# Attention: the order of key transposes, key-value products and phase sums on TensorE

**Profiler page.** How to read it: one execution, slowest core, us unless ns; L and a number is a source line. 1 busy time by engine, 2 the same in 40 slices (tenths; PEclk the granted TensorE clock), 3 DMA queues, 4 the chain that set the end, 5 groups by cost and what they waited for, 6 DMA issues and landing times.

```text
span 971.7 us, 17966 instructions
## 1 busy us (share of the span) xinstructions
PE 915.8 (94%) x6799; PEld 812.2 (84%) x6799; DVE 454.1 (47%) x712; ACT 410.5 (42%) x625; POOL 388.1 (40%) x230
## 2 busy tenths in 40 slices
PE   1789999989999999999999999999999999999996
PEld 1578988878898668988899989998988889898986
DVE  4979999999874412447522222222313130313130
ACT  5888988778572422232222232321322131213121
POOL 6648565765744247716527726700010101010101
PEclk9999999999999999999999999999999999999998
DMA  9714552552392375435244436120100101000000
GB/s 236 141 42 90 101 107 59 123 116 59 94 281 91 120 252 189 147 106 172 71 151 148 155 107 205 42 59 17 42 25 27 40 3 63 0 33 1 33 1 33
DMA packets 160151, 91.81 MB, mean 94 GB/s; under 512 B 128576, under 2 KB 152896, under 8 KB 160064
## 3 DMA queue, kind: packets, MB, share of 16 engines
q1 hardware_dynamic: 146336, 66.42, 25.6%
q10 hardware_dynamic: 10656, 14.69, 4.8%
q0 software_dynamic: 3072, 9.49, 2.5%
HBM read 71.77 MB, written 18.81 MB: 93 GB/s over the span
## 4 chain that ended last, share of the span: by engine, by line
PE 76%; DVE 12%; ACT 4%; issue 4%; POOL 2%; SPq 0%; DMA 0%; ACTq 0%; DVEq 0%; POOLq 0%
PE psum L1995 20%; PE psum L1949 12%; PE psum L1927 12%; PE psum L2007 10%; PE psum L427 7%; PE psum L1763 3%; PE psum L1830 3%; PE psum L1789 3%; DVE wfold_half L1613 2%; PE psum L1781 1%; DVE arena L1290 1%; PE psum L1800 1%; PE psum L1747 1%; DVE arena L1213 1%; PE psum L1697 1%
## 5 line engine op out<-in xcount | busy, mean ns | idle before, releaser
L1995 PE MATMUL psum<-x2t,ring 128*128 128x512 f32 x864 | 197.5, 390 | 0.7 <-DVE arena L1597 0.7
L1995 PEld LDWEIGHTS psum<-x2t,ring 128*128 128x128 f32 x864 | 161.9, 188 | 34.5 <-DVE arena L1597 1.0
L427 PE MATMUL psum<-arena 128*128 128x128 f32 x925 | 126.1, 278 | 30.5 <-DVE arena L1213 19.8
L834 POOL DMA_INDIRECT out_dram<-arena x24 | 23.1, 962 | 316.2 <-ACT arena L1191 316.2
L427 PEld LDWEIGHTS psum<-arena 128*128 128x128 f32 x925 | 106.7, 142 | 44.1 <-POOL arena L663 19.6
L1927 PE MATMUL psum<-ring,f_xt 128*128 x558 | 135.7, 396 | 3.2 <-DVE f_xt L1603 3.0
L1949 PE MATMUL psum<-ring,f_ht 128*128 x744 | 137.0, 338 | 0.0
L1949 PEld LDWEIGHTS psum<-ring,f_ht 128*128 128x128 f32 x744 | 128.2, 188 | 0.2
L1651 DVE TENSOR_TENSOR ab_f<-psum,a_sb 128x512 f32<-128x512 f32 x48 | 33.2, 692 | 201.5 <-ACT a_sb L1181 201.5
L1927 PEld LDWEIGHTS psum<-ring,f_xt 128*128 128x128 f32 x558 | 102.6, 188 | 25.0 <-issue 4.3
L2007 PE MATMUL psum<-wfold_half,ab 128*128 128x384 f32 x576 | 102.8, 336 | 0.0
(11 more groups left out here) (178 smaller groups left out, 1375.4 us busy)
## 6 DMA issues: line engine op xcount, KB each, us to landing
stage<-in_moe_w_dram SPq DMA_DIRECT2D x16, 1536.0 KB, 7.5
y_dense<-arena ACTq DMA_DIRECT2D x31, 194.0 KB, 2.5
arena<-x_by_expert ACTq DMA_DIRECT2D x28, 194.0 KB, 2.4
arena<-in_a_re_dram SPq DMA_DIRECT2D x24, 192.0 KB, 3.8
arena<-in_a_im_dram SPq DMA_DIRECT2D x24, 192.0 KB, 4.0
arena<-in_q_dram SPq DMA_DIRECT2D x24, 192.0 KB, 2.7
arena<-in_k_dram SPq DMA_DIRECT2D x24, 192.0 KB, 3.6
arena<-in_v_dram SPq DMA_DIRECT2D x24, 192.0 KB, 3.9
```

The costliest lines, as they stand in the source:

```text
L427: return nc.tensor.transpose(psum[:, bank, c0:c0 + P], src, ident)
L1995: last = mm(psum[:, bank, :], m_half[m][x][:, kc, j * P:(j + 1) * P], x2t[y][:, kc, :], start=(kc == 0 and x + y == 0), stop=(kc == KC - 1 ...
```

**Timings so far.**

- time, median of 3 runs: 968.16 us (966.84 to 968.67)
- span of the profiled execution: 971.7 us
- TensorE busy: 915.8 us, 94%
- VectorE busy: 454.1 us, 47%
- ScalarE busy: 410.5 us, 42%
- GpSimd busy: 388.1 us, 40%
- TensorE busy in 400 to 971 us: 560.45 us of 571

**Computes.**

```python
mag = np.sqrt(a_re * a_re + a_im * a_im)
scale = np.minimum(mag, 0.999) / (mag + 1e-06)
a_re_n, a_im_n = (a_re * scale, a_im * scale)
for t in range(S):
    ar, ai = (a_re_n[:, :, t, :, None], a_im_n[:, :, t, :, None])
    new_re = ar * S_re - ai * S_im
    new_im = ar * S_im + ai * S_re
    kv = np.einsum('bhd,bhe->bhde', k[:, :, t], v[:, :, t])
    S_re, S_im = (new_re + kv, new_im)
    y[:, :, t] = np.einsum('bhd,bhde->bhe', q[:, :, t], S_re)
...
expert_idx = np.argmax(logits, axis=1)      # one expert for each of 3072 rows
ye = np.maximum(xe @ w1[e], 0.0) @ w2[e]
...
h = (x @ w1) * (x @ w2) @ w3
return (h @ w_out)
```

**Modification.** In ScalarE's stream the copies of the transposed keys of chunk k-1 move within step k from behind the copy of its outputs to the step's top, ahead of the rows out. In TensorE's stream their transposes move from the end of step k to its top, as the first work of the step. The key-values move from behind the scores of the following step to directly ahead of the outputs of their own chunk. All phases of a step now stand behind the decay columns, ahead of key-values and outputs. The waits follow: the inputs of chunk k wait for the copies of all earlier chunks' transposed keys, the transposes wait for one chunk less of weighed inputs, and key-values wait for their values to be loaded.

```diff
--- before.py
+++ after.py
@@ -981,6 +981,8 @@
                 m, p = n + 1, n + 2
                 if k and prepared(k - 1):
                     whole_turns(*divmod(prepared(k - 1)[-1], K))
+                if k and (k - 1) % C < C - 1:
+                    key_rows(k - 1)
                 if k >= 2:
                     rows_out(k - 2)
                 if i == 0:
@@ -1013,8 +1015,6 @@
                     upper_first(0)
                 if 1 <= k <= K * U:
                     rows_t(k - 1)
-                    if (k - 1) % C < C - 1:
-                        key_rows(k - 1)
                 if k == 0:
                     ratio_check(1)
                 if i == 0 and n < U:
@@ -1706,8 +1706,7 @@
                     pe.wait_ge(scan_done, K)
                 if k0:
                     pe.wait_ge(kt_done, k0)
-                if k0 >= 2:
-                    pe.wait_ge(ktt_copied, 2 * states_before(k0 - 1))
+                    pe.wait_ge(ktt_copied, 2 * states_before(k0))
                 for g in range(HP):
                     last = tr(K_BANK, g * P, pair_rows(kp, i, g))
                 last.then_inc(k_done, 1)
@@ -1719,8 +1718,8 @@
 
             def key_rows(k0):
                 u, i = divmod(k0, K)
-                pe.wait_ge(qm_done, min(K * U, k0 + 2))
-                pe.wait_ge(kt_done, min(K * U, k0 + 2))
+                pe.wait_ge(qm_done, k0 + 1)
+                pe.wait_ge(kt_done, k0 + 1)
                 n = states_before(k0)
                 for x in range(2):
                     if n:
@@ -1732,12 +1731,14 @@
             def key_values(k0):
                 u, i = divmod(k0, K)
                 n = states_before(k0)
+                if i == 0:
+                    pe.wait_ge(v_loaded[u % 2], 16 * K * (u // 2 + 1))
                 pe.wait_ge(ktt_copied, 2 * n + 2)
                 if n:
                     pe.wait_ge(state_done, n)
-                if k0 >= PICKED and (k0 - PICKED) % C == 0:
-                    pe.wait_ge(slot_chain, 2 * ((k0 - PICKED) // C) + 1)
-                if k0 == K * U - 3:
+                if k0 >= PICKED + 1 and (k0 - PICKED - 1) % C == 0:
+                    pe.wait_ge(slot_chain, 2 * ((k0 - PICKED - 1) // C) + 1)
+                if k0 == K * U - 2:
                     pe.wait_ge(bad_ready, 1)
                 for g in range(HP):
                     for x in range(2):
@@ -1833,26 +1834,23 @@
 
             def step(k):
                 n, i = divmod(k, K)
+                if k and (k - 1) % C < C - 1:
+                    key_rows(k - 1)
                 if k >= 2:
                     rows_t(k - 2)
                 if 1 <= k <= K * U:
                     scores(k - 1)
-                if k >= 2 and (k - 2) % C < C - 1:
-                    key_values(k - 2)
                 if 0 < k < K * U:
                     inputs_t(n, i)
                 for a in prepared(k):
                     decay_cols(*divmod(a, K))
-                    if a != prepared(k)[-1]:
-                        phases(*divmod(a, K))
+                    phases(*divmod(a, K))
                 if 1 <= k <= K * U:
+                    if (k - 1) % C < C - 1:
+                        key_values(k - 1)
                     outputs(k - 1)
                     if k >= PICKED + 1 and (k - PICKED - 1) % C == 0:
                         rank_rows((k - PICKED - 1) // C, rank_done, hot_done)
-                    if (k - 1) % C < C - 1:
-                        key_rows(k - 1)
-                for a in prepared(k)[-1:]:
-                    phases(*divmod(a, K))
                 if k == K * U - 2:
                     pe.wait_ge(okay_done, 1)
                     mm(psum[:, RANK_BANK, OKAY_COL:OKAY_COL + 1], ones, okay, start=True, stop=True).then_inc(okay_sum, 1)
```

**Estimate beforehand.** TensorE and VectorE were taken to bound the kernel together; 5.5 + 2.5 + 2.4 - 5 = +5.4 us, less 1 us for stalls on VectorE-bound steps, gave 972.5 us, range 965 to 979.

**Outcome.** Change in run time: +4.0%.

The changed kernel takes 1005.98 us (median of 4 runs, 1004.22 to 1010.42) against 968.33 us: a ratio of 1.0396, with a 95% interval of 1.0379 to 1.0413. It is 37.65 us slower. (The first three of the four runs of the kernel before gave the 968.16 of its table.)

The account below looks back on a forecast made before the run.

Parts of the forecast that it names:

- which gives the mask about 2 us more room: In a full step, decay and phase blocks between scores and outputs were to give the mask about 2 us more.
- The state's wait: Steps 20 to 23: key-values wait for the state VectorE writes behind the mask, about 1.5 us each, 5.5 us in all.
- The copies' waits: Where a third step ends, inputs wait for ScalarE's transposed-key copies: 1.1 us, twice or three times, 2.5 us.
- The rows wait for the copy of the outputs: Where a batch ends, no key transposes cover the outputs' copy: 0.8 us, three times, 2.4 us.
- The gain in the middle steps: Looser mask and query waits in the middle steps give back perhaps 5 us of the 12.
- The strongest case for the other side: VectorE pulls middle steps down to TensorE's work; some 10 us of waits go, about 964 us; faster by over 0.2%: 0.27.
- the prediction's own net of 4.4: Whole kernel: costs 5.5 + 2.5 + 2.4, gain 5, less 1 us for stalls on steps bound by VectorE.

**Why the prediction was wrong.**

It said 972.5 us, 4 us slower, with a range of 965 to 979. The direction was right; the time is 1005.98, far outside.

**The main cause, which the prediction did not have.** A third of the phase sums read an arctangent that ScalarE makes in that very step, behind an exponential, a square and a table load. Moved ahead of key-values and outputs, these phases make TensorE stand still for it in each of six steps, 3.1 to 4.0 us each: 25.0 us before the phases against 2.9 in the kernel before. Three runs show that it is this wait. With only those phases put back at the end of the step the kernel took 980.54 us, with all of them put back 981.12, and with TensorE's order as changed but ScalarE making the arctangent first, 984.22. The move of the phases alone, on the kernel before, cost 21.7 us. The step that failed is the one that counted the moved phases as pure gain, "which gives the mask about 2 us more room". It asked what the block now covers, and not what the block itself waits for. The timeline of the kernel before would have told: there the arctangent ended at 137.8 for phases that began at 140.1. Take out the 3.8 us of outputs and key transposes ahead of them (136.25 to 140.07), and the phases come 1.5 us before it. That forecasts the wait and not its size: with the move of the phases alone five of the six waits were 3.0 to 3.2 us, and in the whole change, where ScalarE also makes the key copies, 1.1 us, ahead of it, up to 4.0.

**The wait costs more than it lasts.** Each of the six is followed by a stretch of 4.5 us at a mean granted clock of 0.50 to 0.65, so part or all of it at the lower of the two levels, 1.2 GHz instead of 2.4. The phases and key-values of one such step, from 155.28 to the start of the outputs at 158.87, took 3.6 us; in the kernel before, at a granted clock of 1.00, such phases took 0.9 us (starts 140.07 to 140.97) and the key-values 1.07 (133.73 to 134.80). That is 1.6 us on top of the 4.0 of this one. Over the whole run TensorE's busy time rose by 4.6 us for the same matmuls. The Trainium skill, "TensorE: Matmul & The Clock Gate", in "What's actually happening", says that the throttled state is the default and that activity releases it. The trace agrees: the granted clock was 1.00 in 145.0 to 151.2, ahead of the idle stretch, and 0.62 in the 4.5 us behind it. While TensorE stands still, ScalarE works, and then ScalarE stands still for 6.62 us until the outputs end: the two engines take turns instead of overlapping.

**The state's wait: as forecast in the changed kernel, larger without the moved phases.** The prediction had the key-values, now ahead of the outputs, wait for a state that VectorE writes behind the mask, 5.5 us in the last four steps that make a state, where no decay or phase work is left to cover it. The changed kernel has just that, 4.65 us in those four steps and 0.5 elsewhere:

```profile
306.30 1.14 PE L1748 MATMUL psum<-arena 128*64 128x48 f32 x32 [0.92 <-DVE arena L1303]
...
316.62 1.14 PE L1748 MATMUL psum<-arena 128*64 128x48 f32 x32 [0.73 <-DVE arena L1307]
...
326.95 1.14 PE L1748 MATMUL psum<-arena 128*64 128x48 f32 x32 [1.52 <-DVE arena L1307]
```

The fourth, 1.48 us, ends at 340.43, right behind the state's write at 340.33. The same wait is much larger once the phases stand at the end of the step again: then thirteen such waits end on the state's writes, spread over the attention from 72 us on, and the idle time before the key-values is 20.3 us against 0.5. Mask and state take 2.4 us and only 1.5 us of inputs and decay columns stand beside them. With the state made ahead of the mask as well, the kernel fell from 981.12 to 972.06 us, a ratio of 1.0021 to the kernel before: that order of VectorE's stream is most of what the key moves cost by themselves, 10.7 of 13.6 us. In the whole change the phases, and in one step in three the stand for the arctangent, give VectorE the time, and making the state first was worth some 5 us (1001.97 us). The two causes overlap and their shares of the 37.65 us can't be given as one exact sum.

**The copies' waits: right kind, about double.** The inputs of a step wait for ScalarE's copies of the transposed keys: forecast 2.5 us, found 6.3, none before. Three of these waits, 1.24 or 1.25 us, stand where a third step ends, as forecast at 1.1; one of 0.75 near the end and one of 1.83 at 56.6 us were not. The rows wait for the copy of the outputs: forecast 2.4 us more, found 6.2 us against 2.2. At the four ends of batches it is 0.7 us each, as forecast at 0.8 for three. But the missing key transposes are only half of the reason: with all phases put back behind the outputs, these waits come to 2.5 us in all, so it takes the phases' move too. No run took either away alone. They are part of what remains: 15.5 us with the arctangent made first, 2.9 us with phases back and state first.

**The gain in the middle steps: there, and twice the forecast.** Forecast were 5 us back from looser mask and query waits. By the traces some 10 us of waits went. The wait of the outputs for the mask fell from 3.1 to 1.0 us, that of the decay columns for their scan from 2.8 to 1.2. The largest is one that the profile puts down to no engine: in the kernel before the key transposes stood still seven times, 6.0 us in all, each directly behind the weighing of the next chunk's keys (line 1282), for which the old order had them wait. Here that ends at 221.31:

```profile
220.63 0.68 DVE L1282 TENSOR_TENSOR arena<-psum,arena 128x512 f32<-128x512 f32 x1
...
221.42 1.06 PE L427 MATMUL psum<-arena 128*128 128x128 f32 x8 [0.49 <-issue]
```

The change has them wait for one chunk less, and none of these waits is left. The strongest case for the other side, 964 us, rested on some 10 us of waits that go. They went, but other waits came in their place. (10 us off the 968.2 would be 958; what makes 964 of it isn't said.)

**What the sum comes to without the arctangent.** Over 30 to 400 us of the two traces TensorE's idle time grew by 27.0 us. The phases' wait is 22.0 of them. The rest, 5.0, is near the prediction's own net of 4.4: its costs were some 4.5 us too small and its gain some 4 to 5 us too small as well, so that agreement is luck in part. It doesn't mean that the key moves cost 5 us by themselves; they cost 13.6.

**What to carry to other kernels.**

A block that stands last in its step may stand there because its input is the last to come. Before moving a block ahead of others, follow each of its inputs to the instruction that makes it, and compare that instruction's end with the block's new start, for every step of the period and not for the one in view: here one step in three held 22 of the 27 us by which TensorE's idle time grew. Where a product moves ahead of others on one engine, the update that it waits for has to move ahead on its own engine too.

**What the runs showed of the hardware.**

- Stands of TensorE of 3.1 to 4.0 us within an otherwise busy stretch were followed by a lower granted clock, six of six in the changed kernel: 0.50 over the next 4.5 us behind the wait that ended at 77.3, 0.62 behind that at 155.3, where the kernel before has 1.00 in the same step (139 to 143 us). With the arctangent made first, waits of 0.6 to 1.1 us in the same places were followed by 1.00, and the phases behind the longer ones took 1.16 us instead of 2.07.
- The length of one stand doesn't settle it alone. With the phases moved alone, the 3.05 us stand that ended at 111.6 was followed by 1.00 over 4.5 us, that of 3.04 us at 148.3 by 0.50. In the kernel before 0.54 was granted in 201.7 to 205.2, behind stands of only 1.92 and 0.93 us at 199.6 and 201.7.
- A table load of ScalarE took 1.28 us each time, and the next activation began 0.02 us behind its end (152.76 to 154.04, then 154.06). The Trainium skill, "ScalarE: Activation LUTs", in "What ACT_TABLE_LOAD costs", has about 1283 ns for the load, with which the trace agrees. For a switch to a different set it adds about 1380 ns of drain; here the whole switch, from the end of one activation at 152.74 to the start of the next at 154.06, took 1.32 us.
